# Twenty groups of a chunked delta-rule scan prepared ahead of it instead of sixteen, and then one per step

**Trace summary.** How to read it: one execution, slowest core, us unless ns; L and a number is a source line. 1 busy time by engine, 2 the same in 40 slices (tenths; PEclk the granted TensorE clock), 3 DMA queues, 4 the chain that set the end, 5 groups by cost and what they waited for, 6 DMA issues and landing times.

```text
span 1100.6 us, 24169 instructions
## 1 busy us (share of the span) xinstructions
PE 1053.8 (96%) x9418; PEld 884.0 (80%) x9418; DVE 665.8 (60%) x1124; ACT 591.8 (54%) x1160; POOL 470.5 (43%) x739
## 2 busy tenths in 40 slices
PE   9688978998999999999999999999999999999998
PEld 6477867988978888888888888888888888888887
DVE  5974676334469888788878879754343433333332
ACT  3644443444579787877777778553333333333322
POOL 5284804784059878777877788300000000000000
PEclk9898888999999999999999999999999999999999
DMA  9968787576522010100101012140101001010000
GB/s 216 205 126 197 165 176 159 104 186 170 133 58 73 15 58 1 58 1 1 59 1 58 1 58 67 34 129 1 58 1 38 21 1 58 1 58 1 4 26 29
DMA packets 177810, 77.17 MB, mean 70 GB/s; under 512 B 139456, under 2 KB 165184, under 8 KB 176576
## 3 DMA queue, kind: packets, MB, share of 16 engines
q1 hardware_dynamic: 167712, 70.90, 26.0%
q10 hardware_dynamic: 9984, 4.72, 1.7%
HBM read 54.63 MB, written 20.71 MB: 68 GB/s over the span
## 4 chain that ended last, share of the span: by engine, by line
PE 79%; DVE 9%; POOL 4%; issue 3%; DMA 2%; ACT 2%; SPq 1%; ACTq 0%; DVEq 0%; POOLq 0%
PE ps L1183 11%; PE ps L1185 11%; PE ps L1184 11%; PE ps L1169 11%; PE ps L1170 11%; PE ps L1171 11%; PE ps L593 2%; PE ps L575 2%; PE ps L568 2%; PE ps L524 2%; DVE scan_x L899 2%; POOL shared L460 2%; POOL scan_x L453 2%; DVE shared L906 1%; PE ps L551 1%
## 5 line engine op out<-in xcount | busy, mean ns | idle before, releaser
L1169 PE MATMUL ps<-x_split,weights 128*128 128x512 f32 x576 | 224.9, 390 | 2.7 <-DVE g_lo L1330 2.2
L1183 PE MATMUL ps<-g_hi,weights 128*128 128x512 f32 x576 | 224.1, 389 | 0.1
L1170 PE MATMUL ps<-x_split,weights 128*128 128x512 f32 x576 | 224.2, 389 | 0.0
L1171 PE MATMUL ps<-x_split,weights 128*128 128x512 f32 x576 | 224.1, 389 | 0.0
L1184 PE MATMUL ps<-g_lo,weights 128*128 128x512 f32 x576 | 224.1, 389 | 0.0
L1185 PE MATMUL ps<-g_hi,weights 128*128 128x512 f32 x576 | 224.1, 389 | 0.0
L1340 DVE TENSOR_TENSOR common<-common 128x512 f32<-128x512 f32 x96 | 66.3, 691 | 135.4 <-ACT common L1242 133.8
L1248 ACT ACTIVATE g_hi<-common 128x512 fp32r<-128x512 f32 x96 | 60.7, 633 | 140.6 <-PE ps L1185 136.2
L1169 PEld LDWEIGHTS ps<-x_split,weights 128*128 128x128 f32 x576 | 108.1, 188 | 26.4 <-DVE g_lo L1330 3.3
L1411 POOL TENSOR_TENSOR common<-common,g_hi 128x512 f32<-128x512 f32 x96 | 124.4, 1295 | 9.1 <-DVE g_hi L1318 9.1
L1404 POOL TENSOR_TENSOR common<-common 128x512 f32<-128x512 f32 x96 | 124.5, 1297 | 8.1 <-POOL common L1397 0.2
(11 more groups left out here) (117 smaller groups left out, 1893.5 us busy)
## 6 DMA issues: line engine op xcount, KB each, us to landing
scan_late<-kq_in SPq DMA_DIRECT2D x10, 896.0 KB, 7.3
shared<-w_in SPq DMA_DIRECT2D x32, 192.0 KB, 2.6
shared<-w_out SPq DMA_DIRECT2D x32, 192.0 KB, 3.2
scan_late<-q_in SPq DMA_DIRECT2D x12, 448.0 KB, 4.6
x_first<-y_t ACTq DMA_DIRECT2D x48, 96.0 KB, 3.2
shared<-x_first SPq DMA_DIRECT2D x6, 768.0 KB, 5.8
x_second<-shared SPq DMA_DIRECT2D x6, 768.0 KB, 4.2
shared<-x_second SPq DMA_DIRECT2D x6, 768.0 KB, 5.8
```

What stands on the lines that cost most here:

```text
L1169: pe.matmul(bank(n), lo, x_hi[:, slot, k, :], start=(k == 0), stop=False)
L1170: pe.matmul(bank(n), hi, x_lo[:, slot, k, :], start=False, stop=False)
L1171: mm = pe.matmul(bank(n), hi, x_hi[:, slot, k, :], start=False, stop=(k == KT - 1))
L1183: pe.matmul(ps_y[m], lo, g_hi[:, d, :], start=(f == 0), stop=False)
```

**Old kernel.**

| | before |
|---|---|
| median of 3 runs | 1103.47 us (1097.82 to 1105.52) |
| profiled execution | 1102.34 us, span 1100.6 us |
| TensorE busy | 1053.8 us (96%) |
| VectorE busy | 665.8 us (60%) |
| ScalarE busy | 591.8 us (54%) |
| GpSimd busy | 470.5 us (43%) |
| stretch 100 to 130 us: TensorE busy, granted clock, DMA share | 25.39 us, 0.83, 0.87 |
| stretch 160 to 190 us | 20.88 us, 0.88, 0.80 |
| stretch 220 to 250 us | 29.55 us, 1.00, 0.79 |

**Task.**

```python
# q, k, v: (4, 8, 768, 48) f32; beta: (4, 8, 768)
k_n = k / (norm(k) + 1e-6)
for t in range(S):                       # a state of 48 x 48 for each of 32 heads
    y[t]  = q[t] @ state
    v_old = k_n[t] @ state
    state = state + beta[t] * outer(k_n[t], v[t] - v_old)
x = y as (3072 tokens, 384)
h = x @ w_in                             # (384, 2048), then a rational function of h
g = (a0 + a1*h + a2*h^2 + a3*h^3) / (1 + |b0|*|h| + |b1|*h^2 + 1e-6)
x = g @ w_out                            # (2048, 384)
out = square(relu(x @ w2_in)) @ w2_out
```

**Patch.** Groups 16 to 19 are prepared before the scan, while VectorE inverts round 0; from step 1 each step prepares one group, 19 ahead, up to step 28. All scaling of n after the first eight groups is ScalarE's, and it stands in one piece behind the copy of the cross product. VectorE scales z ahead of the products. Square sums and the factors made of them come all at once, two steps before their first use; those of groups 16 to 19 stand inside the inversion of round 0, at operation 46. VectorE now inverts the round with index 4 (in the steps 22 to 30, seven operations each) and GpSimd those with index 1, 2, 3 and 5; GpSimd no longer waits for the end of round 0 before it begins round 1. The last n is stored in SP's step 29, and the blocks of round 5 are loaded in its step 30.

```diff
--- before.py
+++ after.py
@@ -48,11 +48,10 @@
     SB = CHUNKS - 1
 
     RING = 32
-    UPFRONT = 16
+    UPFRONT = 20
     FIRST = 8
-    TWICE = (2, 8)
     PLACES = ((0, 1), (2, 3), (4, 5, 6, 7))
-    LEAD = UPFRONT + TWICE[1] - TWICE[0]
+    LEAD = UPFRONT - 1
     LAST_MM = GROUPS + 2
 
     W_LOADS = {31: (0,), 32: (1,), 34: (2,), 35: (3,), 37: (4, 5), 39: (6, 7), 42: (8,), 43: (9,), 44: (10,), 45: (11,),
@@ -63,32 +62,25 @@
     LOADS = 16 * (SUB + 3)
     INV_OPS = 2 * BL - 2
     INV_RING = 3
-    INV_OUT = (None, 6, 13, 23, 28, 36)
-    DVE_ROUND, DVE_STEPS, DVE_OPS = 3, range(12, 22), 6
+    INV_OUT = (None, 6, 14, 22, 31, 36)
+    DVE_ROUND, DVE_STEPS, DVE_OPS = 4, range(22, 31), 7
     POOL_ROUNDS = tuple(r for r in range(1, ROUNDS) if r != DVE_ROUND)
     V_BY_DVE = tuple(range(1, QUADS))
-    WARM_FIRST, WARM_SUMS, WARM_FROM, FIRST_OP = 12, 2, 34, 2
+    WARM_FIRST, WARM_SUMS, WARM_EARLY, WARM_FROM, FIRST_OP = 12, 2, 22, 36, 2
     NORM_CHUNKS = ((0, 1, 2, 3),) + tuple((h,) for h in range(4, QUADS))
     NORM = 7
-
-    def mid_group(n):
-
-        return UPFRONT + 2 * n - TWICE[0] - 1 if TWICE[0] <= n <= TWICE[1] else None
+    SUM_OP = 46
 
     def end_group(n):
 
-        if mid_group(n) is not None:
-            return mid_group(n) + 1
-        if n < TWICE[0]:
-            return UPFRONT + n - 1 if n > 0 else None
-        return n + LEAD if n < GROUPS - LEAD else None
+        return n + LEAD if 1 <= n < GROUPS - LEAD else None
 
     def products_of(n):
 
-        return tuple(g for g in (mid_group(n), end_group(n)) if g is not None)
-
-    DVE_N = tuple(range(FIRST)) + tuple(mid_group(n) for n in range(TWICE[0], TWICE[1] + 1))
-    ACT_N = tuple(g for g in range(GROUPS) if g not in DVE_N)
+        return (end_group(n),) if end_group(n) is not None else ()
+
+    DVE_N = tuple(range(FIRST))
+    ACT_N = tuple(range(FIRST, GROUPS))
 
     def dve_n(g):
 
@@ -100,7 +92,7 @@
 
     def step_of_quad(h):
 
-        return {4: 4, 5: 5, 6: 7}[h] if h <= 6 else 4 * h + 4 - LEAD
+        return 4 * h + 4 - LEAD
 
     with ExitStack() as ctx:
         def sem(name):
@@ -250,10 +242,10 @@
             return k_sq_aside if h in (1, 3) else k_sq
 
         def square_step(h):
-            return 2 * h - 9 if h < 8 else 4 * h - 24
+            return max(4 * h - LEAD - 3, 0)
 
         def scales_step(h):
-            return 0 if h == 4 else square_step(h) + 1
+            return square_step(h) + 1
 
         def norm_chunk(h):
             return next(i for i, c in enumerate(NORM_CHUNKS) if h in c)
@@ -373,38 +365,42 @@
             move_cross(1)
             load_q(0)
             load_k(4)
+            load_kq(4)
             store_n(2)
             store_n(3)
-            load_q(1)
             load_blocks(1)
-            load_kq(4)
-            load_v(1)
             load_k(5)
             load_kq(5)
+            load_q(1)
+            load_v(1)
             load_k(6)
+            store_n(4)
+            load_kq(6)
             load_k(7)
             load_v(2)
             for n in range(LAST_MM):
                 for h in range(2, QUADS):
                     if n == 4 * h - 3:
                         load_cross(h)
-                for h in range(6, QUADS):
-                    if n == {6: 4, 7: 5, 8: 7}.get(h, 4 * h - 26):
+                for h in range(7, QUADS):
+                    if n == 4 * h - LEAD - 4:
                         load_kq(h)
-                if n == INV_OUT[1] - 1:
-                    store_inverse(1)
                 for h in range(9, QUADS):
                     if n == 4 * h - 26:
                         load_k(h)
-                for h in range(4, QUADS):
+                for h in range(5, QUADS):
                     if n == step_of_quad(h):
                         store_n(h)
+                if n == step_of_quad(5):
+                    load_blocks(2)
+                if n == INV_OUT[1]:
+                    store_inverse(1)
                 for r in range(2, ROUNDS):
                     if n == INV_OUT[r]:
                         store_inverse(r)
                 if n == 4 * 2 - 2:
                     load_inverse(2)
-                for r in range(2, ROUNDS):
+                for r in range(3, ROUNDS):
                     if n == step_of_quad(2 * r + 1) + 1:
                         load_blocks(r)
                 for h in range(3, QUADS):
@@ -488,8 +484,6 @@
             write_lower(0)
             for r in range(1, ROUNDS):
                 write_lower(r)
-                if r == 1:
-                    pool.wait_ge(inverse_turned, 1)
                 if r in POOL_ROUNDS:
                     invert(r)
             ff.gpsimd(pool)
@@ -500,7 +494,7 @@
 
                 zeros = z_cross[:, :, :].rearrange("r p d -> r (p d)")
                 for _ in range(count):
-                    pe.matmul(banks[0][:, 0:width], zeros[:, 0:P], zeros[:, 0:width], start=True, stop=True)
+                    pe.matmul(banks[4][:, 0:width], zeros[:, 0:P], zeros[:, 0:width], start=True, stop=True)
 
             def products_ready(g):
 
@@ -634,11 +628,18 @@
             warm(WARM_FIRST)
             pe.wait_ge(sum_ready, 4)
             warm(WARM_SUMS)
-            for g in range(UPFRONT):
+            for g in range(2 * FIRST):
                 products_ready(g)
                 for p in range(PAIRS):
                     products(g, p)
-            pe.wait_ge(p_copied, FIRST + 1)
+            pe.wait_ge(p_copied, FIRST + 5)
+            for i in range(WARM_EARLY, WARM_FROM, 2):
+                pe.wait_ge(dve_inv_step, i)
+                warm(1, 5 * C)
+            for g in range(2 * FIRST, UPFRONT):
+                products_ready(g)
+                for p in range(PAIRS):
+                    products(g, p)
             for i in range(WARM_FROM, INV_OPS - FIRST_OP, 2):
                 pe.wait_ge(dve_inv_step, i)
                 warm(1, 5 * C)
@@ -709,7 +710,7 @@
                     act.wait_ge(n_first, g + 1)
                 act.activation(group(g)[:, :, D2:D2 + C], np_bank(g)[:, :, C:2 * C], ACT.Copy).then_inc(p_copied, 1)
 
-            def take_n(g, pairs=range(PAIRS)):
+            def take_n(g):
                 h = g // 4
                 act.wait_ge(np_done, g + 1)
                 act.wait_ge(scale_ready, norm_chunk(h) + 1)
@@ -718,12 +719,11 @@
                     act.wait_ge(cross_moved[h % 2], 32)
                 else:
                     act.wait_ge(n_stored[h % 2], STORES * (h // 2 - 1))
-                for p in pairs:
+                for p in range(PAIRS):
                     at = g * PAIRS + p
                     mm = act.activation(n_all[:, h % 2, g % 4 * PAIRS + p, :], np_bank(g)[:, p, 0:C], ACT.Copy,
                                         scale=key_beta[:, at:at + 1])
-                if PAIRS - 1 in pairs:
-                    mm.then_inc(n_ready, 1)
+                mm.then_inc(n_ready, 1)
 
             def take_z_first(n):
                 act.wait_ge(z_open, n + 1)
@@ -767,45 +767,46 @@
                 if g % 4 == 3:
                     for s in range(0, SUB, 2):
                         pack_blocks(g // 4, s)
-            for g in range(FIRST, UPFRONT):
+            for g in range(FIRST, 2 * FIRST):
                 take_n(g)
-            for g in range(FIRST, UPFRONT):
+            for g in range(FIRST, 2 * FIRST):
                 copy_products(g)
             squares(4)
             scale_first_v()
+            roots(norm_chunk(4))
+            for g in range(2 * FIRST, UPFRONT):
+                take_n(g)
+                copy_products(g)
             act.wait_ge(const_ready, CONSTS)
             act.wait_ge(inverse_turned, 1)
             for groups in PLACES[0:2]:
                 for s in range(2):
                     act.activation(*place(groups, s), ACT.Copy).then_inc(placed_by_act, 1)
-            roots(norm_chunk(4))
             for n in range(LAST_MM):
                 new = [g for g in products_of(n) if g in ACT_N]
                 if n < GROUPS:
                     take_z_first(n)
-                for g in new:
-                    take_n(g, range(2))
                 if n >= 2:
                     take_y(n - 2)
                     take_state(n - 2)
+                for h in range(5, QUADS):
+                    if n == scales_step(h):
+                        roots(norm_chunk(h))
                 if n in X_SPLITS:
                     ff.split_x_hi(act, X_SPLITS.index(n), 0)
                 if n < GROUPS:
                     take_cross(n)
                 for g in new:
-                    take_n(g, range(2, PAIRS))
+                    take_n(g)
                 if n == 0:
                     for s in range(2):
                         act.activation(*place(PLACES[2], s), ACT.Copy).then_inc(placed_by_act, 1)
                 if n >= 3 and n % 2 == 1:
                     store_y((n - 3) // 2)
                 for h in range(5, QUADS):
-                    at = square_step(h)
-                    if n == at:
```

(50 more changed lines are left out.)

**Estimate beforehand.** Round 5's way was taken to bound the scan's end: 55 + 119 + 41 = 215 us to the end of step 28, plus 62 us, step 40 near 277 instead of 270.55; about 6.5 us lost, 1110 us, between 1095 and 1126.

**Outcome.** The kernel now needs 2.6% more time.

| | before | after |
|---|---|---|
| median of 4 runs | 1104.49 us (1097.82 to 1106.86) | 1132.83 us (1129.72 to 1135.15) |
| span of the profiled execution | 1100.6 us | 1130.1 us |
| TensorE busy | 1053.8 us (96%) | 1060.8 us (94%) |
| TensorE waiting for an inverse, 50 to 340 us (before: 50 to 310 us) | 2.0 us, once | 28.9 us, 4 times |
| last store of n issued | 208.18 us | 237.23 us |

The ratio is 1.0265, with an interval of 1.0212 to 1.0317. The whole loss lies in the scan: from step 40 on the two traces run some 29.5 us apart, and the feed-forward layers are unchanged.

What follows compares the result with a forecast made beforehand.

Steps and rivals of the forecast that it cites:

- The direction: Whole kernel: about 6.5 us lost, 1110 us; within 1% 0.55, slower by over 1% 0.35.
- round 5 as what decides the end: End of the scan: round 5's way from its last stored n to step 40, not TensorE, sets the time.
- a fixed 62 us: Round 5, from the store of its last n to step 40: about 62 us, the same after the change.
- The later last group: Scan: the last group is prepared at the end of step 28 instead of 25, and the last store waits for it.
- 5.4 us each for the steps 0 to 21: Scan, steps 0 to 21: 5.4 us per step, 119 us in all.
- a start at 55 us: Start of the scan: about 2.5 us later, near 55 us, as sums and factors of groups 16 to 19 stand inside round 0.
- 5.8 us each for the steps 22 to 28: Scan, steps 22 to 28: 5.8 us each, 41 us in all, as VectorE inverts and first waits for its blocks.
- Round 4 will also be late but hides in the wait for round 5: Step 32: round 4's inverse comes late, but that hides in the wait for round 5; no size given.
- TensorE's pace without gaps, 1093 us: Rival, steps 1 to 28 at 5.1 us without gaps, way 56 us, step 40 near 260; faster by over 1%: 0.10.

**Why the prediction was wrong in size: the way was watched for the last rounds and not for the first.**

The main cause of the loss is that a round's inverse now comes too late for the round's first step. The way from the store of its last n over DRAM, the inversion and DRAM again to that step took 62.4 us for round 5, and the steps that have to cover it are too few for it. For the rounds 3 to 5 the change itself took three away: their last group is prepared 19 steps before its own step instead of 22. With the three steps put back and the rest of the change kept, the kernel took 1095.8 us instead of 1132.8; with VectorE's round left in the steps 22 to 30 besides, as the change has it, 1105.4 us. With the shorter lead kept and most of the inversion left out, so that the way became shorter, it took 1107.1 us. Step 40 comes 30 us later than before (by ScalarE's copies of the cross product): 17 us of that come after step 16, where the rounds 3 to 5 are needed, and the first 13 are there by step 16, which only needs rounds that had lost no lead.

- **The direction, and round 5 as what decides the end: right.** The forecast took the way from the last store of n to step 40 as a fixed 62 us. It measured 62.4 us before (208.18 to 270.55 us; the 208.66 of the forecast is the second of its four transfers) and 62.4 us after (237.23 to 299.66 us), and the scan ended as much later as that store went out later.
- **The later last group: right, and about half of the shift.** The store waits for step 28 instead of 25. Three plain steps are 13 us of the 29.
- **The failed step: 5.4 us each for the steps 0 to 21.** With a start at 55 us and 5.8 us each for the steps 22 to 28, it put the end of step 28 at 215 us. The last store went out at 237.23 us, 22 us later, and 22 us on the forecast of 1110 are 1132. The steps 0 to 21 took 6.3 us each, 138.3 us instead of 119, which is 19.5 us of the 22; the steps 22 to 28 took 41.7 us against 41, and the start came 4.3 us later than before instead of 2.5. What the forecast put at nothing are the waits for the inverses of the rounds 1 and 2: the two steps in which they fall took 17.0 and 12.5 us, and the other twenty 5.4 us on the mean. It took the steps' mean from the old trace, where TensorE waited for an inverse once, for 2.0 us, and asked of the rounds 4 and 5 alone whether they would be in time.
- **Why a mean hid it.** The last group of each of the rounds r = 2 to 5 is now prepared in step 8r - 12, which leaves eleven whole steps before step 8r. At 4.3 us, which an undisturbed step takes, or 5.3 us, the mean of the steps up to 28 but for 8, 16 and 23, these are 47 to 58 us, less than the 62. For the rounds 3 to 5 it was fourteen steps before, 60 us or more. For round 2 it was only ten, but those took 64 us. Round 3 didn't show as a wait of TensorE: VectorE first waited 5.6 us in step 22 for the blocks of round 4, its work for step 23 stood behind that, and step 23 took 13.9 us. This the forecast had in its 5.8 us, as the other six steps of that stretch took 4.6 on the mean.
- **"Round 4 will also be late but hides in the wait for round 5": right for this kernel.** TensorE waited 8.4 us ahead of step 32, but by then the last store of n was out, and the way of round 5 ended the chain all the same. It isn't free elsewhere: with the longer lead, where round 5 is on time, the same late round 4 made step 32 take 7.8 us longer in the trace, and the kernel took 9.6 us more (1105.4 against 1095.8 us).
- **The rival "TensorE's pace without gaps, 1093 us": its premise held for plain steps only.** Its 5.1 us a step were even more than most undisturbed steps took (4.1 to 5.0 us). Faster steps don't bring a result sooner when each eighth one waits for something that takes a fixed time; they bring the wait. Steps 17 to 22 gained 6.4 us on before, and step 23 gave 6.4 us back.

One part isn't a matter of the lead alone. Rounds 1 and 2 have their last groups no later than before, yet TensorE waited 10.1 and 5.7 us for them ahead of the steps 8 and 16. GpSimd ended them within 2 us of before, at 86.1 and 138.4 us (86.9 and 136.8 before), but they were stored at 96.24 and 149.50 us, behind stores of n in SP's queue, where the kernel before stored them at 86.94 and 136.80 us. Moving the store of round 1 cut the first wait to 3.8 us but brought step 8 no sooner. Moving both stores brought step 16 forward by 6.3 us in the trace, and step 47 by as much, though the load that brings the inverse of round 2 back was still behind stores of n. The medians, 1129.0 and 1129.1 us, differ from 1132.8 by less than their intervals settle, and no run moves the loads too, so what the order costs in all stays open.

Most of that time in the queue is the issuing itself: ahead of the inverse of round 1 the six stores took SP 8.2 us from 85.78 us on, and then it waited 1.9 us for them, until 95.85, to load the blocks of round 2. The Trainium skill says in "DMA: Bandwidth & Descriptors", section "Anatomy of one DMA — SWDGE (gpsimd) path", that a wait on a semaphore happens on the issuing sequencer before dispatch; by that rule whatever stands behind a waiting load waits too, and for the 1.9 us this trace agrees, as the inverse went out only at 96.24.

With the longer lead the stores of n fall into other steps, so its 37 us hold some of this order as well: 13.7 us of the gain are there by step 16, and 22.9 us come between step 16 and step 40. For that stretch the change needs 139.6 us and the kernel before 122.7; the two kernels that only mend the order need 137.8 and 139.5, the longer lead 116.7, or 123.9 with round 4 as late as in the change, and the shorter inversion 126.1. How much of the first 13.7 us is order was not taken apart.

Who inverts which round wasn't it: with GpSimd doing all later rounds the kernel took 1130.2 us; step 23 fell from 13.9 to 6.6 us, and step 24 rose from 6.0 to 11.7, with a wait of 5.2 us for the inverse of round 3.

**What to carry to other kernels.**

When a loop feeds itself through a fixed-time way (store, load, another engine's work, store, load), write down for each use how many iterations lie between the input being ready and the result being needed, times the time of an undisturbed iteration, and compare it with the way. Cutting the lead and making the iterations faster both eat the same slack; a mean per iteration from the old trace hides this, because it has been taken where the slack still was. Look also at what stands ahead of the result's store and of its load in an in-order queue: here two inverses were ready about 10 us before they went out. But count on the lead first: putting them first in the queue brought at most 4 us in the medians, not clear of the noise, and the three steps of lead with what moved with them brought 37.

**What the runs showed of the hardware that wasn't expected.**

- **A wait costs TensorE more than its length.** After the 10.1 us of waiting ahead of step 8, the granted clock was 0.50 in the next 6 us, the lower of its two levels (1.2 GHz), and 0.94 in the 6 after that; in the chain the eight matmuls of the cross product took 1.52 us there (at 109.79 us) and 0.85 us one step later (at 115.50 us). The kernel before had such a stretch too, 0.50 from 112 to 118 us. The view is busy time by stretch of the kernel after (us, busy of TensorE, its weight loads, VectorE, ScalarE and GpSimd, granted clock, DMA share, GB/s):

```profile
96.00:106.00 10.00, 0.47 (x6) 0.30 (x4) 2.98 (x12) 0.00 (x0) 4.19 (x41) 0.65 0.61 145
106.00:112.00 6.00, 5.44 (x108) 5.18 (x110) 0.00 (x0) 1.75 (x6) 5.22 (x11) 0.50 0.67 129
112.00:118.00 6.00, 6.00 (x156) 5.35 (x148) 3.80 (x6) 3.02 (x12) 5.37 (x9) 0.94 0.54 108
```

  The Trainium skill, "TensorE: Matmul & The Clock Gate", section "What's actually happening", has it that the throttled state is the default and activity releases it; the drop to 0.50 behind the long wait agrees.
- **The same six stores of n take SP very different times to issue.** In the change's trace the four stores of blocks and the two of cross blocks took 6.3 us from 237.23 us on (3.96 and 2.38), and 8.2 us from 85.78 us on (3.50 and 4.65); in the kernel with the longer lead 4.1 us from 202.82 us on (3.01 and 1.04). That time is part of every round's way, and it also delays what stands behind it.
